# State reads of a recurrent attention in four 64x64 tiles, a bonus product from whole blocks, and a hand-over on two engines

**Profiler page.** One profiled execution on the slowest core, in us unless ns is written; L12 is line 12 of the kernel. 1 busy time (PEld: TensorE's weight loads), 2 busy tenths in 40 slices (PEclk: granted clock), 3 DMA queues, 4 the chain that ended last, 5 costly groups with the idle time before them and its releaser, 6 DMA issues.

```text
span 322.8 us, 6686 instructions
## 1 busy us (share of the span) xinstructions
PE 314.5 (97%) x2598; PEld 294.8 (91%) x2598; DVE 199.3 (62%) x339; ACT 155.6 (48%) x314; POOL 109.4 (34%) x105
## 2 busy tenths in 40 slices
PE   6989999999999999999999999999999999999996
PEld 2769989898988999898999998899999989999995
DVE  5979996989996398659226166973525456123332
ACT  6478825743665656485555874753214035311100
POOL 5540330264146404732340231580332029213310
PEclk9999999999999999999999999999999999999999
DMA  7996054005413503100033074000000300000012
GB/s 229 405 394 271 3 177 165 2 6 171 167 26 146 171 2 122 57 2 2 6 114 140 3 255 137 0 0 2 0 2 1 122 26 0 1 2 0 0 51 97
DMA packets 11173, 28.07 MB, mean 87 GB/s; under 512 B 1216, under 2 KB 6016, under 8 KB 9856
## 3 DMA queue, kind: packets, MB, share of 16 engines
q1 hardware_dynamic: 10848, 27.33, 24.0%
q10 hardware_dynamic: 288, 0.27, 0.3%
HBM read 24.74 MB, written 2.36 MB: 84 GB/s over the span
## 4 chain that ended last, share of the span: by engine, by line
PE 90%; DVE 5%; issue 1%; DMA 1%; ACT 1%; POOL 1%; SPq 0%; DVEq 0%; ACTq 0%; POOLq 0%
PE dense L817 35%; PE dense L332 5%; PE dense L331 5%; PE dense L333 5%; PE ps L695 3%; PE ps L332 3%; PE ps L331 3%; PE ps L333 3%; PE py L771 2%; PE py L785 2%; PE dense L327 2%; PE pkt L331 2%; PE pkt L332 2%; PE pkt L333 2%; PE pu L332 2%; PE pu L331 2%
## 5 line engine op out<-in xcount | busy, mean ns | idle before, releaser
L610 POOL TENSOR_TENSOR k_l<-sq,k_h 128x512 fp32r<-128x512 f32 x22 | 28.6, 1304 | 39.9 <-ACT sq L1095 39.9
L817 PE MATMUL dense<-xkr_h,wk_h 128*128 128x256 f32 x144 | 38.8, 291 | 0.5 <-DVE x L1433 0.5
L817 PE MATMUL dense<-k_h,wv_h 128*128 128x256 f32 x144 | 39.0, 285 | 0.0
L817 PE MATMUL dense<-k_h,wv_l 128*128 128x256 f32 x144 | 38.6, 283 | 0.0
L817 PE MATMUL dense<-xkr_h,wk_l 128*128 128x256 f32 x144 | 36.1, 282 | 0.0
L817 PE MATMUL dense<-k_l,wv_h 128*128 128x256 f32 x144 | 32.9, 283 | 0.0
L675 POOL TENSOR_TENSOR gated_l<-gf,gated_h 128x384 fp32r<-128x384 f32 x16 | 16.4, 1025 | 46.1 <-ACT gated_h L1231 36.2
L817 PE MATMUL dense<-xkr_l,wk_h 128*128 128x256 f32 x144 | 30.4, 283 | 0.0
L1231 ACT CAST gated_h<-gf 128x384 fp32r<-128x384 f32 x16 | 8.2, 514 | 42.9 <-DVE gf L1581 42.9
L817 PEld LDWEIGHTS dense<-xkr_h,wk_h 128*128 128x128 f32 x144 | 27.5, 191 | 1.3 <-DVE x L1433 0.7
L817 PEld LDWEIGHTS dense<-k_h,wv_h 128*128 128x128 f32 x144 | 27.6, 192 | 0.3 <-issue 0.2
(11 more groups left out here) (268 smaller groups left out, 899.7 us busy)
## 6 DMA issues: line engine op xcount, KB each, us to landing
inw<-in_units SPq DMA_DIRECT2D x10, 1026.5 KB, 5.1
vb<-in_vT SPq DMA_DIRECT2D x12, 256.0 KB, 6.3
wsg_raw<-in_wsgT SPq DMA_DIRECT2D x1, 2304.0 KB, 8.6
out_y<-y_out SPq DMA_DIRECT2D x12, 192.0 KB, 1.9
wk_raw<-in_moe_w_k SPq DMA_DIRECT2D x3, 512.0 KB, 9.0
wv_raw<-in_moe_w_v SPq DMA_DIRECT2D x4, 384.0 KB, 14.2
win_raw<-in_moe_w_in SPq DMA_DIRECT2D x3, 512.0 KB, 5.3
inw<-in_units SPq DMA_DIRECT2D x2, 512.0 KB, 5.2
```

The source lines that it names most:

```text
L610: pool.tensor_tensor(k2_l[:, 2 * n:2 * n + 2], sq[:, j % 2].rearrange("p (g t) -> p g t", g=2), k2_h[:, 2 * n:2 * n + 2], ALU.subtract).th ...
L817: return pe.matmul(pm[bk][:, n * T:(n + 1) * T], weight[:, t, cols], inputs[:, t], start=first, stop=last, skip_group_check=True)
```

**Starting point.**

| | before |
|---|---|
| median of 3 runs | 324.33 us (324.1 to 324.53) |
| profiled execution | 324.56 us, span 322.8 us |
| TensorE matmul busy | 314.5 us, 97% |
| TensorE weight load busy | 294.8 us, 91% |
| VectorE busy | 199.3 us, 62% |
| ScalarE busy | 155.6 us, 48% |
| GpSimd busy | 109.4 us, 34% |
| DMA | 28.07 MB, mean 87 GB/s |

**Task.**

```python
def _attn_ref(r, k, v, w, u):
    for t in range(S):
        cur = np.einsum('bhd,bhe->bhde', u[None] * kt, vt)
        y[:, :, t] = np.einsum('bhd,bhde->bhe', rt, state + cur)
        state = wt[:, :, :, None] * state + np.einsum('bhd,bhe->bhde', kt, vt)

def _moe_ref(x, mu_k, mu_r, w_k, w_v, w_r):
    x_prev = np.concatenate([zeros, x[:, :-1, :]], axis=1)
    xk = mu_k * x + (1.0 - mu_k) * x_prev
    xr = mu_r * x + (1.0 - mu_r) * x_prev
    k = np.maximum(xk @ w_k, 0.0)
    return sigmoid(xr @ w_r) * (k * k @ w_v)

def _moe2_ref(x, w_in, g_ln, w_sg, b_sg, w_out):
    u, v = split(gelu(x @ w_in))
    v_n = (v - mean(v)) / np.sqrt(var(v) + 1e-06) * g_ln
    v_s = np.einsum('ts,bsd->btd', w_sg, v_n) + b_sg[None, :, None]
    return x + (u * v_s) @ w_out
```

**Modification.**

- The state reads take their pairs in the order 0, 2, 1, 3, and for pairs 2 and 3 the two heads are swapped in the output: head 0 goes from partitions 0 to 63 to output partitions 64 to 127, head 1 the other way. Four consecutive products then use four different 64x64 tiles of the array. The value products write to the same places. The layout of v, of u, of the shuffled weights and of the stores of the plain recurrence follows.
- The outputs of units from 2 on lie across two PSUM banks, the second half of pu and the first half of py. The state update, in the first half of pu, no longer clears the bank; the reads wait until the update of the unit before has been read. The flag product moves.
- The bonus of units 0 to 5 is four products of 128x128 from a u laid out as a block (zero off the heads), where it was eight of 64x64. From unit 6 on the constant of heads has a second, swapped version, and two products of 512 columns become four of 256.
- The second of the two small DMAs that spread the last pair's rows is issued by ScalarE for odd units, where the sync engine issued both.
- The first part of the first mix of stage 0 is made by VectorE, where ScalarE made it.
- GpSimd's products of units 4 and 5 wait for their inputs, where they waited for VectorE's r_in. A wait before the move of the last pair is gone.

```diff
...
@@ -95,7 +96,7 @@
         y3, e = put("y3", e, [2, C])
         moves, _ = put("moves", e, [KT, P])
         rk_h, e = put("rk_h", e, [2, WIDE], FR)
-        heads, e = put("heads", e, [P], FR)
+        heads, e = put("heads", e, [2, P], FR)
         junk, e = put("junk", e, [PAIRS, C])
         r1 = e
...
@@ -167,10 +168,13 @@
         assert e <= r3
         x2, e = put("x2", r3, [KT, B * S])
-        par, e = put("par", e, [PAIRS * SLOT + 2 * KT + GT])
-        u_b = par[:, 0:PAIRS * SLOT].rearrange("p (g e) -> p g e", g=PAIRS)
-        mu = par[:, PAIRS * SLOT:PAIRS * SLOT + 2 * KT].rearrange("p (n t) -> p n t", n=2)
-        gln = par[:, PAIRS * SLOT + 2 * KT:]
+        U_COL = PAIRS * P
+        MU = U_COL + PAIRS
+        par, e = put("par", e, [MU + 2 * KT + GT])
+        u_b = par[:, 0:U_COL].rearrange("p (g e) -> p g e", g=PAIRS)
+        u_col = par[:, U_COL:MU]
+        mu = par[:, MU:MU + 2 * KT].rearrange("p (n t) -> p n t", n=2)
+        gln = par[:, MU + 2 * KT:]
         omu, e = put("omu", e, [2, KT])
         outside, e = put("outside", e, [NU])
         flags, e = put("flags", e, [NU])
@@ -188,18 +192,20 @@
         ps = ctx.enter_context(nc.psum_tensor("ps", [P, 2, 512], F32))
-        pkt, pu, py = (ctx.enter_context(nc.psum_tensor(n, [P, 512], F32)) for n in ("pkt", "pu", "py"))
+        pkt = ctx.enter_context(nc.psum_tensor("pkt", [P, 512], F32))
+        puy = ctx.enter_context(nc.psum_tensor("puy", [P, 2, 512], F32))
+        pu, py = puy[:, 0], puy[:, 1]
         dense = ctx.enter_context(nc.psum_tensor("dense", [P, 3, 512], F32))
         pm = [dense[:, n] for n in range(3)]
         NM = len(pm)
-        ring2 = [ps[:, 0], ps[:, 1], pkt[:], pu[:], py[:], *pm]
+        ring2 = [ps[:, 0], ps[:, 1], pkt[:], pu, py, *pm]
         NR = len(ring2)
         STATE = PAIRS * SLOT
         MOVED = range(N)
         def bonus_bank(un):
-            return [py[:], ps[:, 1]][un] if un < N else pm[2] if un == 3 else pkt[:]
+            return [py, ps[:, 1]][un] if un < N else pm[2] if un == 3 else pkt[:]
         def score_banks(un):
@@ -210,7 +216,15 @@
             return [ps[:, 0, 0:C], pkt[:, 0:C]][un] if un in MOVED else y_bank(un)[:, MAIN:WIDE]
         def y_bank(un):
-            return pm[2] if un == 0 else py[:]
+
+            return [pm[2], py][un] if un < N else puy[:].rearrange("p b n -> p (b n)")[:, STATE:STATE + WIDE]
+
+        def slot(g, h):
+
+            return slice(SLOT, 2 * SLOT) if (h if g < PAIRS // 2 else 1 - h) else slice(0, SLOT)
+
+        def flag_place(s, n):
+            return py[0:1, STATE:STATE + n] if s else pu[0:1, STATE:STATE + n]
...
@@ -292,6 +306,13 @@
             return sum(carried(x) for x in range(un))
+        def added_read(eng, n):
+
+            if n > N:
+                eng.wait_ge(z_done, n - N)
+            else:
+                eng.wait_ge(state_done, n)
+
         HANDED = 2
         WIDE_FROM = 3 * N
@@ -357,6 +378,14 @@
                 eng.wait_ge(wl_done, POOL_LOWS.index(low) + 1)
             else:
                 eng.wait_ge(wl2_done, DVE_LOWS.index(low) + 1)
+
+        def hand_on(eng, un, h):
+
+            s, b, _ = place(un)
+            eng.wait_ge(main_done, un + 1)
+            eng.wait_ge(y_done, un + 1)
+            eng.dma_start(X[h * SLOT + D:(h + 1) * SLOT, s % 2, :, b, 1:C + 1],
+                          y3[h * SLOT:h * SLOT + D, un % 2]).then_inc(x_in, 16)
         def weights(eng, name):
             part_split(eng, name, len(parts_of(name)) - 1)
...
@@ -453,12 +482,8 @@
             def give_output(un):
-                s, b, _ = place(un)
-                sp.wait_ge(main_done, un + 1)
-                sp.wait_ge(y_done, un + 1)
-                for h in range(2):
-                    sp.dma_start(X[h * SLOT + D:(h + 1) * SLOT, s % 2, :, b, 1:C + 1],
-                                 y3[h * SLOT:h * SLOT + D, un % 2]).then_inc(x_in, 16)
+                for h in range(2 - un % N):
+                    hand_on(sp, un, h)
             def plain_recurrence(s):
...
@@ -579,7 +605,11 @@
             def products(un):
-                pool.wait_ge(rin_done, un + 1)
+                if un < 4:
+                    pool.wait_ge(rin_done, un + 1)
+                else:
+                    pool.wait_ge(s_in[un % 3], 16 * (un // 3 + 1))
+                    pool.wait_ge(wl2_done, DVE_LOWS.index(("wv", 3, 0)) + 1)
                 if un >= 2:
                     pool.wait_ge(c_mm, un - 1)
                 pool.tensor_tensor(rkp[:, un % 2], inw[:, un % 3, W1:W1 + WIDE],
@@ -592,7 +622,7 @@
                 pool.wait_ge(rin_done, un + 1)
                 pool.wait_ge(c_mm, un - 1)
                 pool.tensor_tensor(blocks(rkp[:, un % 2]), blocks(inw[:, un % 3, W1:W1 + WIDE]),
-                                   u_b[:, :, 0:1].to_broadcast([P, PAIRS, C]), ALU.mult).then_inc(rku_done, 1)
+                                   u_col.unsqueeze(2).to_broadcast([P, PAIRS, C]), ALU.mult).then_inc(rku_done, 1)
                 pool.wait_ge(rku_done, n + 1)
                 pool.tensor_tensor(rkp[:, un % 2], rkp[:, un % 2],
                                    inw[:, un % 3, W1 + WIDE:W1 + 2 * WIDE], ALU.mult).then_inc(rkp_done, 1)
@@ -624,6 +654,7 @@
                 key_low(0, n)
             products(4)
             products(5)
+            pool.wait_ge(rin_done, 6)
             for n in range(KG - 1):
                 key_low(1, n)
             weighted(6)
@@ -718,26 +749,29 @@
                     pe.wait_ge(ktok_done, states(un + 1))
                     pe.wait_ge(bonus_done, un)
                 if un >= WIDE_FROM:
-                    pe.wait_ge(heads_done, 4)
+                    pe.wait_ge(heads_done, 8)
                     pe.wait_ge(rkh_done, un - WIDE_FROM + 1)
                     pe.wait_ge(rkl_done, un - WIDE_FROM + 1)
-                    pe.matmul(pkt[:], heads[:], rk_h[:, un % 2], start=True, stop=False)
-                    pe.matmul(pkt[:], heads[:], rk_l[:, un % 2], start=False, stop=True).then_inc(c_mm, 1)
+                    for n in range(2):
+                        cols = slice(n * WIDE // 2, (n + 1) * WIDE // 2)
+                        pe.matmul(pkt[:, cols], heads[:, n], rk_h[:, un % 2, cols], start=n == 0, stop=False,
+                                  skip_group_check=True)
+                        mm = pe.matmul(pkt[:, cols], heads[:, n], rk_l[:, un % 2, cols], start=False, stop=n == 1,
+                                       skip_group_check=True)
+                    mm.then_inc(c_mm, 1)
                     return
                 for g in range(PAIRS):
                     cols = slice(g * C, (g + 1) * C)
-                    for h in range(2):
-                        head = slice(h * SLOT, (h + 1) * SLOT)
-                        mm = pe.matmul(bonus_bank(un)[head, cols], u_b[head, g], rkp[head, un % 2, cols],
-                                       start=True, stop=True)
+                    mm = pe.matmul(bonus_bank(un)[:, cols], u_b[:, g], rkp[:, un % 2, cols], start=True, stop=True)
                 mm.then_inc(c_mm, 1)
             def flag_of(s):
                 pe.wait_ge(checked, N * (s + 1))
                 if s:
-                    pe.wait_ge(state_done, states(N * s + 1))
-                pe.matmul(pu[0:1, STATE:STATE + N * (s + 1)], ones[:], outside[:, 0:N * (s + 1)],
+                    pe.wait_ge(y_done, N * s + 1)
+                    pe.wait_ge(main_done, N * s + 1)
+                pe.matmul(flag_place(s, N * (s + 1)), ones[:], outside[:, 0:N * (s + 1)],
                           start=True, stop=True).then_inc(flag_mm, 1)
             def add_state(un):
@@ -745,15 +779,15 @@
                 if not carried(un):
                     return
                 pe.wait_ge(ktok_done, states(un + 1))
-                pe.wait_ge(state_done, states(un))
-                if un == 0 or un % N:
-                    pe.wait_ge(flag_done, place(un)[0] + 1)
+                added_read(pe, states(un))
+                if un < N:
+                    pe.wait_ge(flag_done, 1)
                 pe.wait_ge(s_v[un % 3], 16 * (un // 3 + 1))
                 for g in range(PAIRS):
                     for h in range(2):
                         head = slice(h * SLOT, (h + 1) * SLOT)
                         mm = pe.matmul(pu[head, g * SLOT:(g + 1) * SLOT], k_tok[:, states(un) % 2, g, head],
-                                       vb[:, un % 3, g, h, :], start=True, stop=True)
+                                       vb[:, un % 3, g, h, :], start=un < N, stop=True, skip_group_check=True)
                 mm.then_inc(u_mm, 1)
             def y_place(un, g):
@@ -764,12 +798,16 @@
                 pe.wait_ge(state_done, states(un - N + 1))
                 pe.wait_ge(y_done, un)
                 pe.wait_ge(main_done, un)
-                for g in range(PAIRS):
-                    cols = slice(g * C, (g + 1) * C)
-                    for h in range(2):
-                        head = slice(h * SLOT, (h + 1) * SLOT)
```

(80 more changed lines are left out.)

**Effect.** Faster: a run takes 0.83% less time than it did.

With the change the kernel takes 321.52 us (321.02 to 322.37, four runs) where it took 324.22 us: the ratio is 0.9917, with a 95% interval of 0.9890 to 0.9943. That is 2.7 us off, where 4.7 us were forecast.

The account below looks back on a forecast made before the run. TensorE was taken to bound the kernel throughout, busy 97% of the span. State reads 4.1, bonus 0.3 and start 0.5 us summed to 4.9 us, less 0.2 us for new waits: 319.6 us, range 317.9 to 322.8.

Parts of the forecast that it names:

- The bonus: Units 0 to 5: eight 128x128 records in 0.95 to 1.02 us for sixteen 64x64 in 1.02 us, 0.3 us off in all.
- The size of one block: State reads of one unit: sixteen records at an issue pace of 38 ns, 0.61 us instead of 1.02 us.
- The step that failed: State reads: 0.4 us off each of ten carried units, 4.1 us, coming off the end one for one.
- the saving of stage 0: Stage 0: 0.8 us saved, taken up by 1.1 us of slack at the first mix of stage 1.
- new waits: Whole kernel: 0.2 us of the summed 4.9 us gain left to them.
- the four half-width products: Bonus from unit 6 on: four half-width products replace two, no change in time.
- The start: Before stage 0: 0.35 us off by VectorE making the first mix, 0.15 us from the shorter chain before it; 0.5 us in the sum.
- The chain ahead of it: Start, before the first mix: a shorter chain takes 0.15 us off.
- The second queue: Hand-over to stage 1: acts on a path with slack, first mix ready at 52.2 us, asked for at 53.37 us.

Follow-up runs that it names:

- undisturbed trace: The kernel before, unchanged, traced a second time: 324.55 us, span 322.8 us; the last small DMA of unit 3 lands 2.0 us behind its issue, 3.87 us in the first trace.

**Why the prediction was right in its direction and range, and 1.9 us too hopeful.**

**The main cause.** The state reads make the gain. With the heads of two pairs swapped in the output, sixteen records of 64x64 use all four tiles of the array, and a block takes 0.60 us where it took 1.02 us. With the swap alone undone the kernel took 325.0 us against 321.52 us with it and 324.2 to 324.6 us before the change. Of ten blocks, those of units 6 to 11 carry their gain to the end: the stretch from unit 6 to the last stage fell from 83.38 to 80.92 us, 2.46 us, where 6 x 0.42 us is 2.5 us.

**The size of one block was right, for a wrong reason, and so by luck.** The forecast was 0.61 us, and 0.60 us came. The reason given was that records can be issued every 38 ns, a pace taken from the state update. The trace shows four records starting within 0.04 us, so a record every 38 ns is not the limit. What the traces show is a step: about 0.11 us for records of 128 columns, with two records a step on two tiles and four on four, and about 0.15 us more for a block. The value products behind the update need 0.88 us, eight steps of 0.11 us, and the value products of units 10 and 11, which stand right behind 64x64 reads, need 1.02 us. In the kernel before, the reads took 0.87 us where the bonus ahead of them was in 64x64 tiles too (units 2 and 4), and 1.02 us in the other eight units. These lengths put about 0.15 us to a change of the tile size in this kernel. This fits the Trainium skill, "TensorEngine Tiling (Array Packing)", Key Properties, by which tiles load weights and multiply in parallel and a change of the tiling mode drains TensorE. Which products follow each other made no difference that counts: with the pairs in the order 0, 1, 2, 3 the block took 0.61 us.

**The step that failed: ten blocks were counted, six reach the end.** Four fell away in two ways.

- Units 2 and 3. The forecast said that the saving of stage 0 would be kept because the hand-over to stage 1 has 1.1 us of slack. That slack was read at the first mix of stage 1, and waits elsewhere in the stretch take the saving, most of them for VectorE. The scores of unit 3 begin 17.98 to 18.00 us after the first product of stage 0 in all eight traces, 0.1 us behind VectorE's r_in; the changed kernel is ready for them sooner and stands idle for 0.34 us. VectorE's last write of X for unit 3 ends at 25.01 to 25.04 us in all eight traces, with reads of 1.02 us or of 0.60 us; behind it come the small DMAs and the mixes, and the changed kernel then stands for VectorE before a key tile of stage 1 (57.67 us) and for 0.21 us before the scores of unit 4. A further wait is 0.44 us for ScalarE's flag ahead of the reads of unit 3. From the first product of stage 0 to the scores of unit 4 the kernel before took 40.02 us in its undisturbed trace, the one without the late DMA, and the changed one took 40.25 us. 0.8 us of reads and the shorter bonus there are worth nothing. The wait of unit 3's scores in the changed kernel (the profile names no releaser; they start 0.1 us behind the end of r_in):

```profile
39.41 0.69 DVE L1377 TENSOR_TENSOR r_in<-inw,prod 128x512 f32<-128x512 f32 x1
40.20 1.16 PE L726 MATMUL ps<-r_in,k_in 64*128 64x128 f32 x16 [0.34 <-issue]
```

  VectorE itself is later there than in the kernel before: r_in of unit 4 is ready 40.15 us after the first product of stage 0, where it was ready after 39.05 us in the undisturbed trace. The last small DMA lands at 28.3 us in the five traces with reads of 0.60 us, at 27.6 us in the undisturbed kernel before and at 27.3 us with the swap undone. Whether the DMA makes VectorE late, and why it lands later, was not tried.
- Units 4 and 5. The flag product moved into the bank that the next reads write, so the reads wait until ScalarE has read the flag, where only the state update behind them waited. In unit 5 that is 1.09 us, as ScalarE works off a key tile first. The two blocks are shorter all the same: from the scores of unit 4 to the dense block behind unit 5 the changed kernel takes 16.07 us and the one with the swap undone, which has the same wait, 16.84 us. But the kernel before, without the wait, takes 15.91 us. The forecast allowed 0.2 us for new waits. With the flag product and its reading put ahead of that key tile the kernel took 320.63 us, 0.9 us less than as changed, and the stretch of attention units was 0.96 us shorter. So the wait is shown to be a cost on the path, and it was avoidable by order alone.

**The bonus.** Eight records of 128x128 were put at 0.95 to 1.02 us; they take 0.89 us. But the forecast took 1.02 us for the reads of all ten units, and those of units 2 and 4, behind a bonus in 64x64 tiles, took only 0.87 us before the change. Bonus and reads of unit 4 together went from 1.89 to 1.49 us, 0.40 us, where 1.02 us for the reads would have made it 0.55 us. From unit 6 on the four half-width products take what the two took, as forecast, within 0.06 us over six units.

**The start.** 0.35 us was forecast for the first mix on VectorE. VectorE needs 0.64 us for the part that ScalarE makes in 0.5 us, and waits 0.21 us for its own write of X, so the way from X to the first product grew from 1.83 to 1.95 us. With that part back on ScalarE it is 1.83 us again. The chain ahead of it is shorter by 0.36 us (12.92 less 12.67 us, and the 0.11 us lost to the mix), more than the 0.15 us forecast; the traces have it in the two moves of the last pair: the first takes 0.67 us where it took 0.86 us, and the second no longer waits 0.16 us for the value products. The 0.13 us of the shorter bonus of unit 0 do not arrive, as the bonus of unit 1 then waits for GpSimd's product: from the first scores to the move behind it, it is 7.53 us before and 7.57 us after the change.

**The second queue** is worth nothing, as forecast, but not for the reason forecast, a slack of 1.1 us behind it: with both small DMAs on the sync engine the kernel took 321.81 us, and the way from the first product of stage 0 to the key tile of stage 1, on which the changed kernel has no slack left, stayed at 35.45 us. The last of the two DMAs lands at the same time from either queue, 28.3 us after that product.

**What stays open.** The terms give about 2.3 us between two traces that start alike; the medians are 2.7 us apart, with an interval of 1.8 to 3.6 us (324.22 us times 1 less the bounds of the ratio). How early the clock rises moves single executions by more than that difference, and it was not separated in the timed runs. The bonus, GpSimd's earlier start and the wait that was taken out were not run alone; all that is known of them together with the rest is that without the swap they leave the time where it was.

**What to carry to other kernels.**

Products with at most 64 rows and 64 columns can be placed on all four 64x64 tiles by choosing the output half, if the layouts behind them can be permuted on the host; count steps per tile, not records, and add what a change of the tile size costs (about 0.15 us here). A term counts only in the stretches where TensorE ends last: ask this of each block that gets shorter, stage by stage, since here four of ten blocks gave nothing. When a buffer moves to another bank, list who must have read it before the next write, and put that read ahead of the long work of its engine.

**What the runs showed of the hardware.**

**TensorE's pace at the start doubles sooner or later in different executions of one program.** TensorE begins a block of eight float32 records of 128x512 at 2.88 us in every trace. The block is 5.16 us long in one trace of the kernel before and 6.62 us in the other. The weight loads of that second trace:

```profile
4.75 0.34 PEld L327 LDWEIGHTS dense<-one,ident 128*128 128x128 f32 x1 [0.52 <-issue]
5.60 0.34 PEld L327 LDWEIGHTS dense<-one,ident 128*128 128x128 f32 x1 [0.52 <-issue]
...
7.31 0.34 PEld L327 LDWEIGHTS dense<-one,ident 128*128 128x128 f32 x1 [0.52 <-issue]
```

They come every 0.85 us, the pace of the lower level of 1.2 GHz, to 8.16 us; in the first trace they come every 0.43 us, the pace of 2.4 GHz, from 6.16 us on. TensorE was busy without a gap in both. The profile's own figure for the granted clock is 1.00 there in both traces, so the level is read from the pace alone. In the two traces of the kernel before, the late rise did not move the end (both spans are 322.8 us), but the trace with the early rise lost what it had won: it came to stage 0 1.43 us sooner, to the scores of unit 4 0.41 us sooner, after the late DMA, and to the dense block behind unit 5 at the same 78.34 us, after an idle time of 0.28 us that the profile puts down to no one. In the changed kernel the end moved: with a first block of 5.82 us and the mix on ScalarE the span was 319.6 us, with one of 6.68 us 320.6 us.

**The lower level came back behind an idle stretch.** In the trace with the swap undone VectorE's small operation on the parameters took 2.56 us where other traces have 0.42 to 0.47 us, and TensorE stood idle for 2.05 us; what held VectorE was not tried. TensorE had been busy again for about a microsecond when its records grew longer: the move of the last pair behind it took 1.60 us where it takes 0.94 us:

```profile
18.28 0.44 PE L823 MATMUL pkt<-att,vb 128*64 128x128 f32 x4 [2.05 <-issue]
18.52 0.87 PE L823 MATMUL puy<-att,vb 128*64 128x128 f32 x12
19.32 1.60 PE L833 MATMUL puy<-y,moves 128*128 128x128 f32 x6
```

The windows view has the granted clock at 1.00 from 18 to 19 us, at 0.50, the lower level, from 20 to 22 us, and at 1.00 again from 23 us on (window: us, busy us and records of PE, PEld, DVE, ACT, POOL, granted clock, DMA share, GB/s):

```profile
18.00:19.00 1.00, 0.72 (x13) 0.74 (x15) 0.92 (x3) 0.73 (x1) 1.00 (x2) 1.00 0.92 365
20.00:21.00 1.00, 1.00 (x7) 1.00 (x6) 0.04 (x1) 0.00 (x0) 0.00 (x0) 0.50 1.07 381
```

The mean granted clock of that execution is 0.995 of full speed, and its time, 326.43 us, is 1.4 us above the median of its kernel.
